# GpSimd's splits ahead of the even tiles' thresholds in a fused attention and two-MLP kernel

## What was changed

In every slot in which the threshold is that of an even tile, GpSimd now does the split before the threshold; where it is an odd tile's, the split stays behind the threshold. The operations are the same.

```diff
+                        def next_threshold():
+                            if tile_lives(d, m) and tile_lives(d, m + NORM_LAG):
+                                threshold(d, m + NORM_LAG)
+
+                        def split_part():
+                            if not isinstance(d, int) or d < BODIES1:
+                                if j < 3:
+                                    q_part(d, e, j)
+                                elif j < 6:
+                                    if not is_first(d, e):
+                                        k_part(d, e, j - 3)
+                                else:
+                                    w1_part(d, e, j - 6)
+                            elif e == 1 and j < KT:
+                                x0_part(j)
+
                         if tile_lives(d, m):
                             normalise(d, m)
-                            if tile_lives(d, m + NORM_LAG):
-                                threshold(d, m + NORM_LAG)
-                        if not isinstance(d, int) or d < BODIES1:
...
-                        elif e == 1 and j < KT:
-                            x0_part(j)
+                        if (m + NORM_LAG) % 2 == 0:
+                            split_part()
+                            next_threshold()
+                        else:
+                            next_threshold()
+                            split_part()
```

## The computation

```python
scores = scale * np.matmul(q, k.transpose(0, 1, 3, 2))
thresh = np.max(scores, axis=-1, keepdims=True) - tau
scores = np.where(scores >= thresh, scores, -1000000000.0)
scores = scores - np.max(scores, axis=-1, keepdims=True)
attn = np.exp(scores)
attn = attn / (np.sum(attn, axis=-1, keepdims=True) + 1e-09)
return np.matmul(attn, v)
# MLP 1: h = x @ w_in; a gate that is 0 below -1, h above 1, (h + 1)**2 / 4 between; g @ w_out
# MLP 2: h = x @ w_in; h * softmax(h); layer norm, times g_ln; @ w_out
```

## The kernel as it stood

| | before |
|---|---|
| time, median of 3 | 967.85 us |
| the profiled execution's own time | 967.7 us |
| its span in the profile | 965.8 us |
| TensorE busy | 928.5 us (96%) |
| VectorE busy | 514.1 us (53%) |
| ScalarE busy | 433.2 us (45%) |
| GpSimd busy | 496.3 us (51%) |
| granted TensorE clock | 1.0 (mean) |

### Profiler output for the unedited kernel

One profiled execution on the slowest core, in us unless ns is written; L12 is line 12 of the kernel. 1 busy time (PEld: TensorE's weight loads), 2 busy tenths in 40 slices (PEclk: granted clock), 3 DMA queues, 4 the chain that ended last, 5 costly groups with the idle time before them and its releaser, 6 DMA issues.

```text
span 965.8 us, 19985 instructions
## 1 busy us (share of the span) xinstructions
PE 928.5 (96%) x6400; PEld 825.1 (85%) x6400; DVE 514.1 (53%) x1177; ACT 433.2 (45%) x826; POOL 496.3 (51%) x777
## 2 busy tenths in 40 slices
PE   5899999999999999999999999999999999999998
PEld 4677777777777689999999999999999888888886
DVE  6888888888888745323232323233243644444443
ACT  4777777777777644323233323233333422232221
POOL 6787877777776568432423333333384333333330
PEclk9999999999999999999999999999999999999999
DMA  5444443344432200000010100010033111111101
GB/s 141 108 101 127 120 131 109 106 122 131 119 110 72 82 13 26 25 26 25 4 48 1 50 0 24 24 46 24 0 112 109 43 48 44 47 51 43 43 22 34
DMA packets 62646, 60.67 MB, mean 63 GB/s; under 512 B 13328, under 2 KB 54288, under 8 KB 62608
## 3 DMA queue, kind: packets, MB, share of 16 engines
q1 hardware_dynamic: 51152, 46.02, 17.5%
q10 hardware_dynamic: 11456, 14.16, 4.4%
HBM read 36.18 MB, written 14.16 MB: 52 GB/s over the span
## 4 chain that ended last, share of the span: by engine, by line
PE 73%; issue 10%; DVE 8%; POOL 6%; POOLq 1%; ACT 1%; DMA 0%; DVEq 0%; ACTq 0%; SPq 0%
PE rows_ps L1167 21%; PE rows_ps L1223 10%; PE turn_a L1187 5%; PE turn_b L1187 5%; PE bank_d L1187 5%; PE bank_c L1187 5%; PE bank_d L1245 5%; PE bank_c L1245 5%; DVE row_max L658 5%; PE rows_ps L1119 3%; POOL probs L468 3%; PE turn_a L1082 3%; PE bank_d L1102 2%; POOL thresh L461 1%; DVE probs L664 1%
## 5 line engine op out<-in xcount | busy, mean ns | idle before, releaser
L430 POOL TENSOR_TENSOR act_l<-gate,act_h 128x288 fp32r<-128x288 f32 x128 | 103.3, 807 | 223.8 <-ACT act_h L945 223.8
L725 DVE TENSOR_TENSOR gate<-rows_ps,half_relu 128x288 f32<-128x288 f32 x128 | 58.6, 458 | 264.3 <-ACT half_relu L941 264.3
L1167 PE MATMUL rows_ps<-x_h,wi_h 128*128 128x288 f32 x512 | 151.7, 296 | 0.0
L1167 PE MATMUL rows_ps<-x_h,wi_l 128*128 128x288 f32 x512 | 151.2, 295 | 0.0
L1167 PE MATMUL rows_ps<-x_l,wi_h 128*128 128x288 f32 x512 | 150.5, 294 | 0.0
L664 DVE SCALAR_TENSOR_TENSOR probs<-rows_ps,thresh,probs 128x576 f32<-128x576 f32 x144 | 117.5, 816 | 37.9 <-POOL thresh L461 35.4
L945 ACT ACTIVATE act_h<-gate 128x288 fp32r<-128x288 f32 x128 | 57.0, 445 | 154.0 <-PE bank_d L1187 89.9
L854 ACT ACTIVATE probs<-rows_ps,row_max 128x576 f32<-128x576 f32 x144 | 107.0, 743 | 39.9 <-DVE row_max L658 24.1
L1119 PE MATMUL rows_ps<-k_t,q_t 128*128 128x288 f32 x640 | 114.7, 313 | 3.0 <-DVE q_t L646 1.8
L941 ACT ACTIVATE half_relu<-rows_ps,halves 128x288 f32<-128x288 f32 x128 | 64.0, 500 | 119.0 <-PE rows_ps L1167 118.7
L1082 PE MATMUL turn_a<-ident,probs 128*128 128x128 f32 x576 | 90.7, 280 | 23.1 <-POOL probs L468 21.0
(11 more groups left out here) (137 smaller groups left out, 2094.0 us busy)
## 6 DMA issues: line engine op xcount, KB each, us to landing
q_t<-q_t SPq DMA_DIRECT2D x30, 320.0 KB, 4.4
stage<-in_moe_w_in SPq DMA_DIRECT2D x24, 256.0 KB, 3.1
x_raw<-x_scratch SPq DMA_DIRECT2D x8, 576.0 KB, 4.0
x_scratch<-x_sb ACTq DMA_DIRECT2D x8, 576.0 KB, 3.1
q_raw<-in_q SPq DMA_DIRECT2D x16, 256.0 KB, 2.7
k_raw<-in_k SPq DMA_DIRECT2D x16, 256.0 KB, 2.7
v_raw<-in_v SPq DMA_DIRECT2D x16, 256.0 KB, 2.8
wo_raw<-in_moe_w_out SPq DMA_DIRECT2D x8, 512.0 KB, 4.8
```

What stands on the lines that cost most here:

```text
L430: pool.tensor_tensor(dst, src, rounded.bitcast(F32), ALU.subtract).then_inc(done, 1)
L1167: ins = pe.matmul(rows_ps[:, 0, m % 2, 0:CH], w[:, t, P * f:P * f + P], x[:, e, t, :], start=(i == 0), stop=(i == len(jobs) - 1))
```

## On the chip

Change in run time: -0.95%.

The changed kernel takes 958.55 us (957.78 to 959.01) against 967.83 us for the kernel before: ratio 0.9905, 95% interval 0.9894 to 0.9916, that is 9.3 us or 0.95% faster. All of it is won in the attention: the last row maximum starts at 320.56 us instead of 329.68, 9.1 us earlier, and the span ends 9.1 us earlier (956.7 for 965.8 us). A body of the loop, 18 tiles or 9 pairs of tiles, takes 38.75 us instead of 40.0, from the start of a maximum to that of the one 18 tiles on.

The account below looks back on a forecast made before the run. TensorE was taken to limit the attention stage: removing VectorE's waits would give 35 us, but TensorE is idle only 19 us. Taking 18 us gave 967.85 - 18 = 950 us, range 939 to 960.

Parts of the forecast that it names:

- the split delayed both the normalisation and the odd threshold: GpSimd, attention pairs: with the even tile's split moved, normalisation and odd threshold come some 0.84 us earlier in each pair.
- the split would disappear in GpSimd's idle time: Attention loop: the even tile's split (0.86 us) moves into GpSimd's wait for VectorE's maximum, which at 0.9 us about holds it.
- VectorE's wait for the odd threshold would vanish: Attention loop: VectorE's mean wait of 0.53 us before the odd mask goes; removing all its waits would give 35 us.
- The forecast gain of 18 us: Attention stage: 18 us taken off 967.85 us, limited by TensorE's idle time; later stages stay as they are.
- the 19 us that TensorE is idle in the attention: TensorE, busy 113.12 of 120 us mid-stage, leaves 6.88 x 323/120 = 19 us idle, the limit on the gain.
- The feared slowdown: Attention: split overruns the shrunken gap, late even thresholds delay VectorE's masks 0.15 us in 72 pairs, about 979 us; slower 0.06.

## Review

### Why the prediction was right in direction and range, and its gain twice too large

The forecast was a gain of 18 us, to 950 us, with a range of 939 to 960. The kernel went from 967.83 to 958.55 us, a gain of 9.3 us.

The main cause of the gain: in the kernel before, GpSimd's six operations for a pair of tiles (threshold, split and normalisation, twice) and VectorE's next maximum ran one after another in a closed ring, 4.48 us in a typical pair from the threshold of one even tile to that of the next. The ring is closed by VectorE's addition of 1e-9 to the row sums, which stands ahead of the maximum and waits until GpSimd's running operation ends (0.53 us in the median instead of 0.157). That this wait holds the loop is shown by the kernel before with nothing but the addition replaced by a reduction that does not wait: it took 960.87 us, 8.1 us less than the 968.93 us of the kernel before timed beside it. The change has GpSimd do the split ahead of the even threshold, so that normalisation and odd threshold follow at once. In two of the nine pairs of a loop body the split then runs beside the maximum, wholly or in part, and the ring opens; one of them took 3.96 us where the ring would take 4.51, an estimate from the lengths of its operations. In three pairs that took up to 0.31 us longer than the ring, this excess went. Together that is 1.3 us in a body of 40.0 us, about half from each. In seven pairs the ring stayed as long as it was, and there most of the missing gain lies.

- That the split delayed both the normalisation and the odd threshold was right, and TensorE's weight loads wait 17.7 us for normalised probabilities between 100 and 330 us instead of 32.8. When the splits were also put ahead of the odd thresholds, so that only the normalisation came earlier, the gain was 3.3 of 9.3 us. When the splits stayed behind and the odd threshold changed places with the normalisation, which came later, the kernel took 978.45 us.
- That the split would disappear in GpSimd's idle time, some 0.9 us before each even threshold, was the step that failed. This time is not free: GpSimd waits there for a maximum that stands behind VectorE's addition, and the addition waits for GpSimd. When the addition comes as the split starts or just behind, it now waits for the split, and the idle time of 0.88 us follows the split instead of holding it. 36 of 52 additions between 100 and 320 us ended with a split. The idle time before thresholds was 55.5 us between 100 and 330 us before and 45.0 after; the addition grew from 422 to 522 ns in the mean.
- That VectorE's wait for the odd threshold would vanish held (24.6 us to none), but not as a gain in full: 15.9 us came back as a wait for ScalarE's exponential.
- The forecast gain of 18 us, nearly all of the 19 us that TensorE is idle in the attention, was the term mis-sized: 9.3 us came. With the addition replaced by the reduction, the changed kernel took 953.43 us, 15.5 us under the kernel before (968.93 beside it) and 6.2 us further than the change alone. So about 6 of the missing 8.7 us went to the addition, at least 5 of them to its waiting: unhindered, the reduction is only 0.012 us shorter, under 1 us in all. The other 2.5 us did not come even then: TensorE was still idle 0.67 of 40 us, and the forecast counted idle time down to almost nothing.
- The feared slowdown, the moved split overrunning the idle time and holding up VectorE's even masks, was near the mechanism, since the moved split does hold VectorE up. But it acts on the addition ahead of the maximum and not on the even mask, and costs less than the move brings.

That the time lies in the range is partly luck: the range was built on a split that vanishes, and its upper end left 1.45 us when in seven pairs of nine it did not.

The same reduction in the kernel before, without the reordering, gave 8.1 us, nearly as much as the change. The two gains overlap in part: 9.3 + 8.1 = 17.4, together 15.5.

### What to carry to other kernels

Before filling an engine's idle time, follow what it waits for back through the other engines; if the chain comes back to the engine itself, the idle time moves along with the work that is put there. An operation that is much longer than its own shortest run can hold a wait that the profile books as busy time: here the addition took 0.53 us in the median on two elements a partition, against 0.157 at its shortest. So compare the shortest and the median of small operations, and look at what the neighbouring engine ends at that moment. Here replacing one such operation was worth nearly as much as reordering the loop, and both together more than either.

### What the runs showed of the hardware

A 128x2 float32 tensor_scalar of VectorE, SBUF to SBUF, waited for a GpSimd operation that was already running or started at the same moment (within 0.01 us), and ended mostly 0.01 to 0.05 us behind it. This lengthened it from 0.157 to as much as 0.911 us. A tensor_reduce on the same operands took 0.144 to 0.148 us whatever GpSimd ran, and the reciprocal at 217.67 us took 0.15 us in the middle of a GpSimd split.

The Trainium skill, SBUF — State Buffer, section Who interferes with whom, says that VectorE and GpSimd share a port pair which the instruction that issues first holds for its whole length, the other being blocked, that copies, casts and tensor_scalar can take it, and that tensor_reduce on this chip never contends for it. The runs agree, with 0.157 to 0.911 us for tensor_scalar and 0.144 to 0.148 us for tensor_reduce. That the port pair is what the addition waits for is that page's explanation; the runs show the wait, when it ends and that the reduction has none.
